# Attention ahead of two expert layers: another order of VectorE's round, and another split of the turned copies

### Which function is being tuned?

```python
batch, n_heads, seq, head_dim = (2, 8, 768, 64)
n_global, n_local = (8, 96)
scores = scale * np.matmul(q, k.transpose(0, 1, 3, 2))
keep = is_global | is_local          # a band of 96 keys, and 8 global keys
scores = np.where(keep, scores + bias, -1000000000.0)
scores = scores - np.max(scores, axis=-1, keepdims=True)
a = np.exp(scores)
a = a / (np.sum(a, axis=-1, keepdims=True) + 1e-09)
attn_out = np.matmul(a, v)
# then x = _moe_ref(attn_out), out = _moe2_ref(x)
```

### Which lines change?

In VectorE's loop over the blocks, the turned copy comes first, then the reciprocal, then the output copy, and bias and maximum last; before, bias and maximum came first, then the reciprocal, the turned copy and the output copy. Below block 31 ScalarE makes the turned copies of the odd blocks (1, 3, ... 29, fifteen of them) where it made those of blocks 2, 5, ... 29 (ten); VectorE makes the others. From block 31 on the split is as it was.

```diff
-        COPY_ACT = tuple(range(2, 31, 3)) + (31, 32, 34, 36, 37, 38, 39, 40, 41, 42, 44, 45, 46, 47)
+        COPY_ACT = tuple(range(1, 31, 2)) + (31, 32, 34, 36, 37, 38, 39, 40, 41, 42, 44, 45, 46, 47)
...
                 inverse(0)
                 for w in range(UB):
                     m, i = w // QT, w % QT
+                    if w >= 1 and w - 1 not in COPY_ACT:
+                        copy_turned(w - 1)
+                    if w + 1 < UB:
+                        inverse(w + 1)
+                    if w >= 5 and w % 4 == 1:
+                        out_odd(w // 2 - 1)
                     if w + 2 < UB:
                         bias_max(w + 2)
-                    if w + 1 < UB:
-                        inverse(w + 1)
-                    if w >= 1 and w - 1 not in COPY_ACT:
-                        copy_turned(w - 1)
-                    if w >= 5 and w % 4 == 1:
-                        out_odd(w // 2 - 1)
                     if w == RMS - 1:
```

### What does the profiler show before the change?

The page is one execution under the profiler, slowest core; times in us unless marked ns, Lnnn a source line. Parts: engine busy times, 40 slices in busy tenths (PEclk is TensorE's granted clock), DMA queues, the critical chain, the costliest instruction groups (busy, mean ns, idle before and its releaser), DMA issues.

```text
span 782.0 us, 11550 instructions
## 1 busy us (share of the span) xinstructions
PE 758.8 (97%) x4218; PEld 613.9 (79%) x4218; DVE 375.7 (48%) x851; ACT 324.1 (41%) x637; POOL 205.7 (26%) x267
## 2 busy tenths in 40 slices
PE   7999999999999999999999999999999999999994
PEld 5666557887878887788888887798898989898883
DVE  5777866542625235343245662545253455454331
ACT  5788864333242223341135541444242444443321
POOL 5478830000000400003200234332243422242421
PEclk9999999999999999999999999999999999999998
DMA  8768405400010000100333365446164374655221
GB/s 187 209 170 273 116 3 164 152 10 1 1 54 1 2 0 1 54 1 0 108 106 126 93 178 106 121 116 180 23 188 107 99 196 125 162 158 140 46 51 23
DMA packets 76380, 75.30 MB, mean 96 GB/s; under 512 B 46302, under 2 KB 53982, under 8 KB 76320
## 3 DMA queue, kind: packets, MB, share of 16 engines
q1 hardware_dynamic: 68272, 61.64, 26.6%
q0 software_dynamic: 7760, 12.89, 8.8%
q10 hardware_dynamic: 288, 0.00, 0.0%
HBM read 62.32 MB, written 13.75 MB: 97 GB/s over the span
## 4 chain that ended last, share of the span: by engine, by line
PE 87%; DVE 5%; DMA 2%; SPq 2%; issue 1%; ACT 1%; POOL 1%; DVEq 0%; ACTq 0%
PE banks L513 26%; PE banks L544 13%; PE banks L1047 11%; PE banks L1068 10%; PE banks L1110 8%; PE banks L1076 4%; PE banks L1089 4%; PE banks L1722 2%; PE banks L1702 2%; PE banks L1687 1%; SPq L1530 1%; PE banks L1037 1%; DMA rawv<-in_v_dram 1%; DMA rawk<-in_k_dram 1%; PE banks L1668 1%
## 5 line engine op out<-in xcount | busy, mean ns | idle before, releaser
L513 PE MATMUL banks<-XN,W_mid 128*128 128x512 f32 x552 | 134.5, 396 | 0.0
L513 PEld LDWEIGHTS banks<-XN,W_mid 128*128 128x128 f32 x552 | 103.5, 188 | 25.5 <-issue 1.0
L406 POOL DMA_INDIRECT slots<-entry,slot_x x24 | 23.9, 996 | 268.3 <-DVE slot_x L835 261.9
L1068 PE MATMUL banks<-W_mid,XN 128*128 128x512 f32 x240 | 72.2, 399 | 0.0
L513 PE MATMUL banks<-XN,W 128*128 128x512 f32 x288 | 70.5, 397 | 0.0
L513 PEld LDWEIGHTS banks<-XN,W 128*128 128x128 f32 x288 | 53.4, 188 | 14.4 <-issue 2.0
L650 ACT ACTIVATE HT<-act_b 128x512 fp32r<-128x512 f32 x36 | 22.8, 634 | 94.4 <-DVE act_b L756 86.3
L1110 PE MATMUL banks<-W_mid,XN 128*128 128x512 f32 x180 | 56.5, 406 | 0.0
L1606 POOL TENSOR_TENSOR prob<-prob,rinv 128x512 f32<-128x512 f32 (+1 forms) x47 | 47.5, 1010 | 32.5 <-DVE rinv L1909 32.3
L754 DVE TENSOR_TENSOR act_b<-act_b,banks 128x512 f32<-128x512 f32 x36 | 24.7, 686 | 64.5 <-ACT act_b L643 61.4
L934 POOL DMA_INDIRECT out_dram<-xT x16 | 25.5, 1596 | 102.0 <-DVE xT L1249 83.1
(11 more groups left out here) (228 smaller groups left out, 1417.6 us busy)
## 6 DMA issues: line engine op xcount, KB each, us to landing
stage<-in_moe_w_dram SPq DMA_DIRECT2D x64, 512.0 KB, 3.9
rawv<-in_v_dram SPq DMA_DIRECT2D x16, 192.0 KB, 3.3
out_dram<-zrow SPq DMA_DIRECT2D x1, 3072.0 KB, 12.8
moe_rows<-xT SPq DMA_DIRECT2D x12, 256.0 KB, 2.5
rawq<-in_q_dram SPq DMA_DIRECT2D x14, 192.0 KB, 3.2
rawk<-in_k_dram SPq DMA_DIRECT2D x14, 192.0 KB, 3.8
stage<-in_moe_w_gate_dram SPq DMA_DIRECT2D x4, 512.0 KB, 3.6
stage<-in_moe_w_val_dram SPq DMA_DIRECT2D x4, 512.0 KB, 3.8
```

Source lines behind the costliest of these rows:

```text
L513: last = nc.tensor.matmul(bank[2 * kind + n % 2][:], up_weight(kind, hw, k, c), xn[:, hx, k, :], start=(m == 0 and k == 0), stop=(m == 2 a ...
L1068: last = nc.tensor.matmul(bank[5 + t][:], he_pair[:, k, hh, t * P:(t + 1) * P], w2_part(e, hw, k), start=(q == 1), stop=(q == 24))
```

### How long did it take before?

| | |
|---|---|
| time, median of 3 | 785.25 us (784.02 to 785.32) |
| profiled execution | 783.9 us, span 782.0 us |
| TensorE busy, over the span | 758.8 us (97%) |
| VectorE, ScalarE, GpSimd busy | 48%, 41%, 26% |
| granted TensorE clock, mean | 0.997 of full speed |
| chain that ended last, TensorE's share | 87% |
| turned copy of 512 columns, from 20 to 200 us | VectorE 687 ns x17, ScalarE 616 ns x21 |
| output copy of 256 columns, from 20 to 200 us | VectorE 408 ns x12, ScalarE 389 ns x11 |

### What happened to the run time?

Slower: a run takes 0.65% more time than it did.

The change makes the kernel slower: 790.31 us (median of 6, 788.07 to 792.07) against 785.29 us (median of 6), ratio 1.0065, 95% interval 1.0044 to 1.0086. The profiled execution took 792.07 us, among the longest of the six; that of before took 783.9 us, among the shortest. So the spans of the two profiles lie 8.3 us apart, the medians 5.0 us.

What follows compares the result with a forecast made beforehand. The prediction took TensorE to set the pace during attention and the end to follow it: 2.8 us of waits removed less about 1.5 us of new waiting gains 1.3 us, so 785.25 becomes about 784.0 us, range 780.8 to 788.0.

Steps and rivals of the forecast that it cites:

- TensorE sets the pace in attention, and what is lost there reaches the end: Attention: TensorE sets the pace; after it the end follows TensorE almost everywhere, so gains or losses arrive nearly whole.
- Both waits for VectorE's copies can go: Attention, 14 to 112 us: TensorE's waits for VectorE's output copy, 2.1 us, and turned copy, 0.7 us, can vanish.
- The new circle: Each attention round: bias and maximum, exponentials, sum's correction and reciprocal form a dependent loop of some 1.9 us.
- TensorE's 2.14 us: Attention: length of a TensorE round with three turns of raw queries or keys, from 53.25 to 55.39 us.
- The term of 1.5 us: Attention: estimated new waiting of about 1.5 us from the changed order and ScalarE's added copies, set against 2.8 us regained.
- The strongest other side: Attention: loop lags TensorE 0.1 us in some 45 rounds, 4.5 us less 2.8 us, near 787.0 us; slower had chance 0.29.
- The split of the turned copies: Attention: five more turned copies load ScalarE, which also runs the exponentials; no separate size given.

### Why was the prediction wrong?

The main cause of the slowdown is the reciprocal ahead of bias and maximum. Moved by itself, with all else as before, it makes the kernel 0.41% slower (ratio 1.0041, interval 1.0025 to 1.0057, 788.11 us), against 0.65% for the whole change (785.29 to 790.31 us). The reciprocal waits for the exponentials of its block, and the next block's bias and maximum wait behind it, so VectorE and ScalarE take turns instead of overlapping: VectorE's idle time ahead of the sums' correction went from 1.2 to 25.1 us, and ScalarE's idle time for a maximum from 4.6 to 13.0 us. The Trainium skill, on the page "TensorE: Matmul & The Clock Gate" (the table at its head), calls the queues of VectorE, ScalarE and GpSimd "strict FIFO"; the trace agrees, as bias and maximum stood idle behind those 25.1 us of waits.

The price is not the idle time but the length of the round. From block 18 to block 45 a round took 2.15 us before and 2.28 us after, 3.3 us more in 27 rounds. With the sums' correction left out, in the changed order, VectorE waited even longer for exponentials, 30.3 us, but a round took 2.11 us and the kernel 785.22 us; in the old order the same cut left the round at 2.15 us, or 2.08 us without a stretch of lower clock, an estimate.

- *TensorE sets the pace in attention, and what is lost there reaches the end.* The first half holds for the kernel before only: after the change, the chain of waits from 45.8 to 113.7 us has no TensorE step in it. The second half is right. The first down product of the dense layer started at 123.2 us before and at 130.3 us after, 7.1 of the 8.3 us that the profiled span grew by.
- *Both waits for VectorE's copies can go, 2.8 us of gain.* Mechanism right, gain not realized. They fell from 2.8 to 0.3 us, but TensorE then waited 4.3 us for ScalarE's turned copies (0.5 us before), and in all 10.6 us where it had waited 6.3, of which 1.5 us more were for raw keys. With only the turned copy moved ahead the kernel took 784.89 us, ratio 1.0003: TensorE's wait for the copies fell there too, from 2.8 to 0.9 us, and nothing measurable was gained.
- *The new circle takes about 1.9 us, under TensorE's 2.14 us, and costs about 1.5 us in all.* (The circle: bias and maximum, exponentials, the sums' correction, reciprocal, and the next block's bias and maximum.) This is the step that failed. The bare circle was sized well: a round of it took 1.90 us in the trace. But it was compared with TensorE's longest round. Left without waits, TensorE took 9.71 us for five rounds before, 1.94 us each, from 24.00 to 33.71 us of its trace. And what ScalarE and VectorE do besides was charged at a guess. Four rounds in a row took 2.11 us each, with an output copy of 0.40 us, a weight piece of 1.05 us and a turned copy of 0.59 us among them. The term of 1.5 us was to be less than the 2.8 us regained. Measured, the 27 rounds grew by 3.3 us with those waits already gone; the run with the reciprocal alone moved ahead lost some 3 us, where TensorE's waits for VectorE's copies grew from 2.8 to 9.1 us; and the whole change lost 5.0 us.
- *The strongest other side: the circle falls behind TensorE by 0.1 us in each of some 45 rounds, 787.0 us.* This was the right mechanism, and the lag was of the right size: 0.12 us a round. But the 2.8 us taken off for the copies were not regained beside it, and 787.0 us lies 3.3 us below the 790.31 us measured; without that deduction the same sum gives 789.8 us.
- *TensorE's clock* was not in the prediction. It is part of the 8.3 us between the two profiled executions: TensorE was busy for only 0.25 of the 2 us from 36 to 38 us, where it waited for raw keys, and the granted clock was 0.50 from 40 to 42 us, its 1.2 GHz level; after the idle time at 112 to 114 us it was 0.53 from 116 to 118 us. TensorE's busy time over the span grew by 3.8 us with the same products. The Trainium skill, on the same page, section "Part 1: The HAM clock gate", says that the throttled state is the default and that activity releases it; the trace agrees with that order of events. But of the 5.0 us between the medians the clock explains little. Three of the changed kernel's six executions had a mean clock of 0.994 to 0.996 and took 788.07 to 789.69 us; the 19 executions of the kernel before, beside the experiments, with 0.994 or more took 782.55 to 787.81 us, median 784.37. At about the same clock some 4 us remain. The run with the reciprocal alone moved ahead had a higher mean clock (0.995) than the kernel before beside it (0.993) and was slower all the same.
- *The split of the turned copies.* It was counted as a load on ScalarE. Alone, in the old order, it measured 785.82 us, ratio 1.0005 (0.9992 to 1.0018): no cost. The order alone took 790.44 us (1.0047, interval 1.0026 to 1.0069), which the whole change's 1.0065 (1.0044 to 1.0086) does not exceed beyond the intervals; whether the split costs something in the new order is not shown.

The parts don't add up. With the reciprocal back behind bias and maximum and both copies left ahead, the kernel still took 788.29 us (ratio 1.0041): VectorE then waited 7.8 us for value products ahead of the output copy, with bias, maximum and reciprocal behind it, and TensorE waited 6.4 us for GpSimd. With the output copy back behind and the reciprocal ahead it took 789.24 us (1.0047). So either wait put ahead of bias and maximum is enough for a loss of about 3 us, and taking one of them back does not undo it. Both together cost 3.7 us by the ratio of the order alone and 5.1 us by that of the whole change; the intervals overlap, so it is not settled how far the two add. The output copy was not moved ahead by itself.

### What carries over to other kernels?

Before moving an operation ahead of another on an engine that works in order, ask what it waits for, and whether that depends on the operation one turn earlier: then the two engines take turns, and the whole turn, with everything else that these engines do in it, must fit under the pace setter's usual round, not its longest. Here the turned copy, whose input is made before that of the operation it overtook, could be moved for nothing (ratio 1.0003); the reciprocal could not (1.0041), nor could both copies together, the output copy's input coming later (1.0041). Waits that vanish from the pace setter's list are a gain only if the sum of that list falls. And long idle time on an engine that is not the pace setter says little by itself: the kernel with the longest such wait, 30.3 us, took 785.22 us, ratio 1.0015 (0.9999 to 1.0030).

### What did the runs show of the hardware?

The same idle time does not always bring the clock down. With the order alone changed, TensorE was as idle from 112 to 114 us as in the changed kernel, and kept its full clock there:

```profile
112.00:114.00 2.00, 0.75 (x10) 0.54 (x10) 1.43 (x7) 2.00 (x6) 1.04 (x1) 1.00 0.00 0
...
116.00:118.00 2.00, 2.00 (x17) 1.48 (x16) 1.83 (x2) 1.20 (x3) 0.00 (x0) 1.00 0.00 0
```

Nor is a stretch at the lower clock a mark of the new order: that execution was at 0.50 from 14 to 18 us, and so was, from 14 to 16 us, the one with only the turned copy moved ahead. What the lower clock costs shows in the changed kernel's chain, where four up products of the dense layer took 1.71 us from 115.35 us, behind the second idle time, and 0.94 us from 118.65 us, at full clock.

An operation on 2 columns is not free either. The sums' correction took 0.16 us in the median before and up to 0.58 us in some rounds, the reciprocal started 0.20 us behind it at best, and leaving the correction out of all 48 rounds was worth 2.4 us even in the old order.
